# Attention probabilities turned by a transposing DMA in 16-bit halves instead of by TensorE

### Which function is being tuned?

```python
# attention: batch 4, 8 heads, 768 positions, head size 64; a chunk of 32 queries sees
# 8 memory keys, 16 to the left, its own 32 and 8 to the right: 64 keys
scores = scale * np.matmul(q_c, k_full.transpose(0, 1, 3, 2))
a = np.exp(scores - np.max(scores, axis=-1, keepdims=True))
a = a / (np.sum(a, axis=-1, keepdims=True) + 1e-09)
out[:, :, c_start:c_end] = np.matmul(a, v_full)
...
x = out.transpose(0, 2, 1, 3).reshape(3072, 512)
h = x @ w_in                      # 512 x 2048
x = (h * np.cos(h)) @ w_out       # 2048 x 512
...
# router and experts
do_compute = x @ w_skip > 0
e_idx = np.argmax(x[do_compute] @ w_gate, axis=1)
y[mask] = gate_w[mask, None] * (np.maximum(xc[mask] @ w1[e], 0.0) @ w2[e])
```

### What was edited?

For the attention that runs in blocks 1 and later, the four TensorE transposes of a tile's probabilities and the copy out of `turn` are replaced. ScalarE writes the low and the high 16 bits of each 32-bit probability to two planes (`halves`), one DMA issued by SyncE turns both planes, and ScalarE joins the halves into `probsT`. The split stands at site b+3, the join at b+6, and the values products move from site b+6 to b+7 (b is 5, 13 and 21). The attention in block 0 and ahead of it stays. The loads of the router's weights move on SyncE's list from ahead of block 0's attention loads to behind them.

```diff
+ATTENTION_FIRST = []
+for _j, _b in enumerate((5, 13, 21)):
+    ATTENTION_FIRST += [(_b, "scores", _j), (_b + 1, "exp", _j), (_b + 4, "probs", _j), (_b + 4, "sum", _j),
+                        (_b + 6, "values", _j), (_b + 8, "x", _j)]
+
 ATTENTION = []
 for _j, _b in enumerate((5, 13, 21)):
-    ATTENTION += [(_b, "scores", _j), (_b + 1, "exp", _j), (_b + 4, "probs", _j), (_b + 4, "sum", _j),
-                  (_b + 6, "values", _j), (_b + 8, "x", _j)]
+    ATTENTION += [(_b, "scores", _j), (_b + 1, "exp", _j), (_b + 3, "halves", _j), (_b + 4, "sum", _j),
+                  (_b + 6, "join", _j), (_b + 7, "values", _j), (_b + 8, "x", _j)]
...
+        halves = sb("halves", [P, 2, HP * 2 * WIN], U16, offset=O_PROBST)
+        halvesT = sb("halvesT", [P, 2, HP * P], U16, offset=O_XSB)
...
+            def turn_halves(B, j):
+
+                sp.wait_ge(halves_done, 2 * dma_tile(B, j) + 2)
+                wait_x_turned(sp, *((B, j - 1) if j else (B - 1, BT - 1)))
+                carry(sp)
+                sp.dma_start_transpose(halvesT[:, :, :].rearrange("p t (h q) -> p (t h) q", q=P),
+                                       halves[:, :, :].rearrange("p t n -> p (t n)")).then_inc(halves_turned, 16)
...
                         if j == 0 and has_router(B):
                             for n in range(BT):
                                 store(B - 1, n)
+                        if by_dma(B):
+                            turn_halves(B, j)
                         if following:
                             sp.wait_ge(v_full, T + 1)
                             load_v(T + 1, flat(v_sb), v_ld)
+                    if not has_router(B):
+                        load_routing()
...
+                elif step == "halves":
+                    act.wait_ge(exp_done, T + 1)
+                    act.wait_ge(v_full, T)
+                    wait(act, halves_turned, 16 * dma_tile(B, j))
+                    both = probs[:, par_of(half, j), :, :, :].rearrange("p h a k -> p (h a k)").bitcast(U16).rearrange(
+                        "p (n t) -> p n t", t=2)
+                    for t in range(2):
+                        act.activation(halves[:, t, :], both[:, :, t], ACT.Copy).then_inc(halves_done, 1)
+                elif step == "join":
+                    act.wait_ge(halves_turned, 16 * (dma_tile(B, j) + 1))
+                    both = probsT[:, :, :].rearrange("p h q -> p (h q)").bitcast(U16).rearrange("p (n t) -> p n t", t=2)
+                    for t in range(2):
+                        act.activation(both[:, :, t], halvesT[:, t, :], ACT.Copy).then_inc(joined, 1)
```

More of the change, by code:

```diff
@@ L25 @@
 I32 = mybir.dt.int32
+U16 = mybir.dt.uint16
 ALU = mybir.AluOpType
@@ L67, in steps_of @@
     out = {}
-    for site, step, j in sorted((ATTENTION if attention else []) + ((ROUTER if attention else ROUTER_LAST) if router else [])):
+    for site, step, j in sorted((ATTENTION if attention and router else ATTENTION_FIRST if attention else []) + ((ROUTER if attention else ROUTER_LAST) if router else [])):
         out.setdefault(site, []).append((step, j))
@@ L115, in sb @@
                 size *= n
-            size = (size * (2 if dt == BF16 else 4) + 31) // 32 * 32
+            size = (size * (2 if dt in (BF16, U16) else 4) + 31) // 32 * 32
             where = at[0] if offset is None else offset
@@ L151, in program @@
         probs = sb("probs", [P, 2, HP, 2, WIN])
+        O_PROBST = at[0]
         probsT = sb("probsT", [P, HP, P])
+        O_XSB = at[0]
         x_sb = sb("x_sb", [P, HP, 2, HD])
@@ L283, in program @@
         sum_done = sem("sum_done")
+        halves_done = sem("halves_done")
+        halves_turned = sem("halves_turned")
+        joined = sem("joined")
         rsum_done = sem("rsum_done")
@@ L396, in x_bank, with by_dma, dma_tile @@
             return (h_ps[:, 0, :], h_ps[:, 1, :], s_ps[:, 0, :])[j] if is_first(B) else turn[:, 0, :]
+        def by_dma(B):
+            return B >= 1
+        def dma_tile(B, j):
+            return BT * (B - 1) + j
         def wait_probs_turned(eng, B, j):
@@ L401, in wait_probs_turned @@
                 wait(eng, first_full, j + 1)
+            elif by_dma(B):
+                eng.wait_ge(halves_done, 2 * dma_tile(B, j) + 2)
             else:
@@ L415, in wait_probs_taken @@
                 wait(eng, first_free, j + 1)
+            elif by_dma(B):
+                eng.wait_ge(joined, 2 * dma_tile(B, j) + 2)
             else:
@@ L529, in _ @@
             load_out(3)
[L530 to L540, removed]
             def load_list(s, landed):
@@ L545, in load_list, with load_routing @@
                              ).then_inc(landed, 16)
+            def load_routing():
+                for n in range(4):
+                    sp.dma_start(wr[:, n, 1:NL], w_gate[n * P:(n + 1) * P, :]).then_inc(wr_ld, 16)
+                    with nc.allow_non_contiguous_dma(reason="one column of routing weights"):
+                        sp.dma_start(wr[:, n, 0:1], w_skip[n * P:(n + 1) * P].rearrange("(p o) -> p o", o=1)).then_inc(wr_ld, 16)
+                sp.dma_start(flat(w_rep), w_route.unsqueeze(0).to_broadcast([P, NL * D])).then_inc(w_rep_ld, 16)
+                sp.wait_ge(ready, 5)
+                for n in range(6):
+                    sp.dma_start(lists.rearrange("(n p r) c -> n p (r c)", n=6, p=P)[n, :, :],
+                                 empty[:, :].bitcast(F32)).then_inc(emptied, 16)
             def run(B):
@@ L1155, in site @@
                         act.activation(lg_exp[:, :, :], lg_less[:, :, :], ACT.Exp).then_inc(rexp_done, 1)
-                    elif step in ("exp", "probs", "x"):
+                    elif step in ("exp", "probs", "halves", "join", "x"):
                         attend(B, half, step, j)
```

### What did one profiled run look like?

One profiled execution on the slowest core, in us unless ns is written; L12 is line 12 of the kernel. 1 busy time (PEld: TensorE's weight loads), 2 busy tenths in 40 slices (PEclk: granted clock), 3 DMA queues, 4 the chain that ended last, 5 costly groups with the idle time before them and its releaser, 6 DMA issues. The chain is left out here.

```text
span 814.8 us, 18268 instructions
## 1 busy us (share of the span) xinstructions
PE 800.5 (98%) x7362; PEld 708.6 (87%) x7362; DVE 608.3 (75%) x1378; ACT 467.8 (57%) x824; POOL 75.6 (9%) x96
## 2 busy tenths in 40 slices
PE   7999999999999999999999999999999999999997
PEld 4888888898888888888888888889988889999996
DVE  4677868868886887688778868877965887855563
ACT  3778665565556666655665565565465655553441
POOL 1100000020001000100100010001021422222000
PEclk9999999999999999999999999999999999999999
DMA  7972032204121420322032204202207597556300
GB/s 276 389 240 66 27 118 65 66 27 144 66 66 20 158 72 27 104 80 66 27 117 69 74 17 144 66 1 94 89 1 253 195 399 301 199 181 251 123 15 28
DMA packets 43005, 96.15 MB, mean 118 GB/s; under 512 B 9503, under 2 KB 9503, under 8 KB 42784
## 3 DMA queue, kind: packets, MB, share of 16 engines
q1 hardware_dynamic: 39424, 88.59, 31.4%
q0 software_dynamic: 3488, 6.30, 2.3%
HBM read 80.52 MB, written 17.00 MB: 120 GB/s over the span
## 5 line engine op out<-in xcount | busy, mean ns | idle before, releaser
L899 PE MATMUL h_ps<-xT_hi,in_hi 128*128 128x384 f32 x512 | 179.8, 351 | 0.1
L899 PE MATMUL h_ps<-xT_hi,in_lo 128*128 128x384 f32 x512 | 172.7, 337 | 0.0
L899 PE MATMUL h_ps<-xT_lo,in_hi 128*128 128x384 f32 x512 | 172.0, 336 | 0.0
L913 PE MATMUL y_ps<-out_hi,g_lo 128*128 128x512 f32 x384 | 151.8, 395 | 0.0
L913 PE MATMUL y_ps<-out_lo,g_hi 128*128 128x512 f32 x384 | 151.4, 394 | 0.0
L913 PE MATMUL y_ps<-out_hi,g_hi 128*128 128x512 f32 x384 | 150.3, 391 | 0.3 <-DVE g_lo L1476 0.3
L1384 DVE CUSTOM_DVE_ANT_0 products<-x,w_rep 128x512 bf16<-128x512 f32 x189 | 129.9, 687 | 2.4
L1164 ACT ACTIVATE us<-h_ps 128x384 f32<-128x384 f32 x128 | 62.3, 486 | 109.7 <-PE h_ps L899 108.8
L1188 ACT ACTIVATE us<-us 128x384 f32<-128x384 f32 x128 | 67.3, 526 | 90.9 <-DVE us L1472 90.5
L899 PEld LDWEIGHTS h_ps<-xT_hi,in_hi 128*128 128x128 f32 x512 | 96.2, 188 | 5.0 <-DVE xT_lo L1364 0.3
L899 PEld LDWEIGHTS h_ps<-xT_lo,in_hi 128*128 128x128 f32 x512 | 96.4, 188 | 2.1
(11 more groups left out here) (209 smaller groups left out, 1310.3 us busy)
## 6 DMA issues: line engine op xcount, KB each, us to landing
raw_b<-w SPq DMA_DIRECT2D x32, 512.0 KB, 6.4
raw_a<-w SPq DMA_DIRECT2D x32, 512.0 KB, 6.9
k_sb<-qk SPq DMA_DIRECT2D x22, 512.0 KB, 4.6
v_sb<-v SPq DMA_DIRECT2D x22, 512.0 KB, 3.9
x_mid<-x SPq DMA_DIRECT2D x24, 256.0 KB, 5.0
out<-x SPq DMA_DIRECT2D x24, 256.0 KB, 5.3
q_sb<-qk SPq DMA_DIRECT2D x22, 256.0 KB, 3.3
in_raw<-w_in SPq DMA_DIRECT2D x4, 1024.0 KB, 7.4
```

What stands on the lines that cost most here:

```text
L899: last = pe.matmul(h_ps[:, f % 2, 0:BN], w[:, dc, f * P:(f + 1) * P], x[:, half, dc, :], start=(n == 0), stop=(n == 3 * DC - 1))
L913: last = pe.matmul(y_ps[:, j, :], g[:, f % RING, j * P:(j + 1) * P], w[:, f, :], start=(f == 0 and n == 0), stop=(f == FT - 1 and n == 2))
```

### How fast was the old version?

| what | before |
|---|---|
| median of 3 runs | 814.84 us |
| the profiled execution: its own time | 816.44 us |
| the profiled execution: span in the profile | 814.8 us |
| TensorE matmul busy | 800.5 us (98%) |
| VectorE busy | 608.3 us (75%) |
| ScalarE busy | 467.8 us (57%) |
| GpSimd busy | 75.6 us (9%) |
| DMA | 96.15 MB, mean 118 GB/s |

### What did the forecast say?

TensorE was taken to bound the kernel; about 1.2 us waiting for the join less 0.35 us saved loses 0.8 us per tile, 15 us over 18 tiles, giving 829 us, range 818 to 856; slower by over 0.2%: 0.83.

### What happened to the run time?

The kernel now needs 2.6% more time.

The changed kernel takes 835.9 us (median of 4 runs, 835.39 to 838.01) against 815.05 us of the kernel before in runs beside it: a ratio of 1.0255, 95% interval 1.0238 to 1.0272. It is 20.9 us slower by the medians; the profiled spans, 833.8 and 814.8 us, differ by 19.0 us.

A forecast was written before the change was run, and what follows sets the result against it.

The forecast's parts named there:

- The date of the join: Per tile, TensorE reaches the values products at about 240.1, the join behind the cosine ends about 241.3: 1.2 us waiting.
- The DMA has time to spare: Transposing DMA can start at about 234.5, wanted at 240.1; estimated 3.3 us, 2 over; if 8 us, 2.4 more lost per tile.
- The saving of 0.35 us per tile: Four transposes removed from TensorE in each of 18 tiles, 0.35 us per tile, 6.3 us in all.
- the opening claim of the forecast: TensorE, busy 70.00 of 70.00 us, bounds the kernel: what leaves its stream is gained, what it waits for is lost.
- The strongest way to the other side: Join done when TensorE arrives, through shorter 16-bit copies or an earlier cosine: 6.3 us stay, 808.5 us; faster: chance 0.12.
- The split and the router loads: Splitting copies fall into ScalarE's idle time, costing nothing; router loads behind block 0's loads are off the path, under 1 us.

### Why was the prediction right, and where it fell short?

The kernel is 20.9 us slower (835.9 against 815.05 us) mainly because TensorE waits 1.2 us in each of 18 tiles, 21.2 us in all, for the join: the two ScalarE copies that put the turned 16-bit halves together again. The join stands on ScalarE behind a cosine that VectorE releases late. With the join ahead of that cosine and nothing else changed, the kernel took 812.9 us, and TensorE waited for no join.

**The date of the join: right.** The forecast said that TensorE, saved the transposes and with the values products moved behind the first products, arrives 1.2 us ahead of a join that follows the cosine. The traced wait is 1.19 us. That the size agreed so closely was luck in part, since two errors cancel. A joining copy takes 0.756 us and not the 0.58 us of the old copy out of PSUM, and the two overlapping copies end some 0.2 us later after the cosine than forecast. And TensorE arrives about 0.3 us later against the cosine than forecast, after waiting for `g_lo` on the way, as told below.

**The DMA has time to spare: right.** The forecast gave it about 3.3 us from a plain copy of the same size and 2 us of slack; it lands in 2.7 us, 2.8 us ahead of the join. Sending it twice in a row left the time at 835.8 us. The Trainium skill, "Advanced Engine Details and Errata", section "X-Bar Transpose (TRN2)", says that transposing DMAs are as fast as regular ones on this chip. The trace agrees as far as one size shows it: 2.7 us beside a median of 3.0 us for a plain 256 KB load of `q_sb` in the same run.

**The saving of 0.35 us per tile: the term that failed.** The forecast took 1.2 us of waiting less 0.35 us saved, 0.8 us per tile or 15 us. Measured from one tile to the next, by the start of the same copy out of `h_ps`, the period went from 19.56 to 20.62 us: 1.06 us, 19.1 us over 18 tiles, the difference of the profiled spans. The step that failed is the opening claim of the forecast, that whatever leaves TensorE's stream is gained. TensorE was busy all the time, yet `g_lo`, the remainder that its second products need and that VectorE makes at the end of an unbroken run of work, was ready only 0.25 us before its first use and 0.08 us before the weight load ahead of that. With the transposes gone TensorE waits for it once a tile, 0.24 us and 0.11 us of slower restart, as much as the transposes had taken. Taking three of the four transposes out of the kernel before and changing nothing else shortened the stretch of the first products by 2.3 us, where about 5.9 us of TensorE's work had gone, with the same wait in the trace. And when one router dot product was moved out of VectorE's run, with the join early, the wait fell from 7.7 to 0.8 us and the kernel from 812.9 to 807.5 us. The same move in the kernel before changed nothing (815.1 us).

Not all of the saving was lost. With the join early and the wait for `g_lo` still whole the kernel took 812.9 us against 815.8 us of the kernel before beside it. Part of this is the product that had stood behind the transposes: it took 0.26 us to the next, and without them 0.17, which the forecast had not counted.

**The strongest way to the other side: its number wanted one condition more.** It said 808.5 us if the join is done when TensorE arrives. The early join alone met that condition and gave 812.9 us, because the saving went into the wait for `g_lo`; with that wait removed too the kernel took 807.5 us. So the idea of the change pays, 1.0% of the kernel before, with the join re-placed on ScalarE and a dot product on VectorE. With the values products back at their old place, ahead of the first products of the next step, it does not (824.2 us).

**The split and the router loads: right for this kernel.** The splitting copies fell into idle time of ScalarE, and with the router loads put back the kernel took 837.0 us. But the split seems to be free only while VectorE is the later one: with the dot product moved and the join left late the kernel took 827.1 us, 8.8 us less, where 12.6 were expected, and `g_lo` then waited 0.17 us for the `g_hi` that stands behind the split.

The fastest kernel lies 8.2 us below before, and its stretch of first products is 8.9 us shorter. The transposes' start-to-start time explains 6.3 us, and the quicker product behind them 1.6 us (0.26 less 0.17, over 18 tiles). About 1 us of the stretch stays open.

### What carries over to other kernels?

An engine busy 100% of a stretch is not proof that work taken from it is gained: look how long before its use each operand was ready, and count on little beyond the smallest such slack: here 0.08 us from the weight load and 0.25 us from the product, and 0.13 us per tile gained of 0.33 removed. When work moves to an engine that runs through an ordered list, its date is set by what stands ahead of it in that list; here one site earlier was worth 23 us, and a second DMA of 2.7 us cost nothing. Ask of a new route first when its result is wanted and which chain of work sets that time, then move work that can run in idle time elsewhere out of that chain.

### What did the runs show of the hardware?

A ScalarE copy of 128x512 16-bit elements from one plane to every second 16-bit place of SBUF (the join) took 0.756 us; the other way round, from every second place to one plane (the split), 0.631 us; a 128x512 copy of 32-bit elements out of PSUM 0.58 us. Halving the element did not shorten the copy, as far as these compare: the 32-bit copy came out of PSUM, the others out of SBUF.

A transposing DMA of 128 x 1024 16-bit elements from SBUF to SBUF landed 2.7 to 2.8 us after its issue in all 18 cases of the changed kernel. SyncE took 1.24 us to issue one.

GpSimd copies and VectorE instructions slowed each other: with 1.88 us of GpSimd copies under way, a VectorE dot product took 1.12 us instead of 0.69 and a rounding 0.91 instead of 0.36; the GpSimd copies themselves ran from 0.76 to 1.31 us each. With the join on GpSimd the kernel took 811.9 us, with it on ScalarE 807.5 us. The Trainium skill, "SBUF — State Buffer", section "SBUF: two separate sides", says that among the engines' ports only a pair shared by VectorE and GpSimd causes contention, and that the instruction that gets it first locks it to its end. The stretched instructions agree with that: the rounding, 0.36 us long otherwise, ended 0.2 us behind the second copy. No run here shows a lock as such.
